# Attention ahead of two feed-forward layers, rebuilt: a pair's heads in the two partition halves, splitting on GpSimd, one PSUM bank and one copy for a step's transposes, the inverse widened in another form

**Trace summary.** How to read it: one execution, slowest core, us unless ns; L and a number is a source line. 1 busy time by engine, 2 the same in 40 slices (tenths; PEclk the granted TensorE clock), 3 DMA queues, 4 the chain that set the end, 5 groups by cost and what they waited for, 6 DMA issues and landing times.

```text
span 667.9 us, 9785 instructions
## 1 busy us (share of the span) xinstructions
PE 641.1 (96%) x3264; PEld 522.2 (78%) x3264; DVE 286.0 (43%) x695; ACT 246.6 (37%) x574; POOL 155.3 (23%) x94
## 2 busy tenths in 40 slices
PE   3888899999999999999999999999999999999997
PEld 3666667778888888888888888888888888888885
DVE  6999988752222332223333364222332222422222
ACT  5676666764442332223222242222322223322221
POOL 6555454215441000000366665000000000000000
PEclk9999888999999999999999999999999999999999
DMA  8343431203221000000022221000010000010001
GB/s 313 148 155 123 149 116 55 86 4 124 95 94 64 0 1 1 0 1 0 31 94 94 94 86 41 0 1 1 0 64 0 1 1 0 9 54 0 0 0 63
DMA packets 12701, 36.16 MB, mean 54 GB/s; under 512 B 1408, under 2 KB 1920, under 8 KB 12672
## 3 DMA queue, kind: packets, MB, share of 16 engines
q1 hardware_dynamic: 12672, 35.79, 15.1%
HBM read 32.64 MB, written 3.15 MB: 54 GB/s over the span
## 4 chain that ended last, share of the span: by engine, by line
PE 91%; DVE 5%; issue 2%; ACT 1%; DMA 0%; POOL 0%; SPq 0%; DVEq 0%; ACTq 0%
PE psum L805 13%; PE psum L806 13%; PE psum L807 13%; PE psum L836 7%; PE psum L838 7%; PE psum L835 7%; PE psum L834 7%; PE psum L839 6%; PE psum L840 6%; PE psum L786 4%; PE psum L745 3%; PE psum L766 3%; DVE denominator L627 2%; PE psum L775 2%; PE psum L762 1%
## 5 line engine op out<-in xcount | busy, mean ns | idle before, releaser
L702 DVE TENSOR_TENSOR gated_split<-gated,gated_split 128x512 fp32r<-128x512 f32 x96 | 74.8, 780 | 182.1 <-ACT gated_split L556 182.1
L805 PE MATMUL psum<-x_split,weights 128*128 128x512 f32 x384 | 149.8, 390 | 0.0
L807 PE MATMUL psum<-x_split,weights 128*128 128x512 f32 x384 | 149.6, 390 | 0.0
L806 PE MATMUL psum<-x_split,weights 128*128 128x512 f32 x384 | 149.6, 390 | 0.0
L556 ACT ACTIVATE gated_split<-gated 128x512 fp32r<-128x512 f32 x96 | 60.7, 632 | 191.3 <-PE psum L840 95.7
L444 POOL TENSOR_TENSOR weights<-stage,weights 128x1024 f32 x28 | 70.8, 2527 | 58.3 <-ACT weights L562 55.4
L805 PEld LDWEIGHTS psum<-x_split,weights 128*128 128x128 f32 x384 | 72.1, 188 | 15.0 <-issue 0.2
L807 PEld LDWEIGHTS psum<-x_split,weights 128*128 128x128 f32 x384 | 72.1, 188 | 15.0
L806 PEld LDWEIGHTS psum<-x_split,weights 128*128 128x128 f32 x384 | 72.2, 188 | 14.9
L838 PE MATMUL psum<-weights,gated_split 128*128 128x512 f32 x192 | 74.9, 390 | 0.8 <-DVE gated_split L702 0.8
L840 PE MATMUL psum<-weights,gated_split 128*128 128x512 f32 x192 | 74.8, 390 | 0.0
(11 more groups left out here) (61 smaller groups left out, 795.9 us busy)
## 6 DMA issues: line engine op xcount, KB each, us to landing
stage<-w SPq DMA_DIRECT2D x32, 512.0 KB, 3.2
k_raw<-kT SPq DMA_DIRECT2D x14, 392.0 KB, 4.7
q_raw<-qT SPq DMA_DIRECT2D x14, 384.0 KB, 5.1
values<-v_keys SPq DMA_DIRECT2D x8, 384.0 KB, 3.0
out<-y_stage SPq DMA_DIRECT2D x12, 256.0 KB, 2.1
k_raw<-kT SPq DMA_DIRECT2D x2, 264.0 KB, 3.5
q_raw<-qT SPq DMA_DIRECT2D x2, 256.0 KB, 4.2
k_raw<-kT SPq DMA_DIRECT2D x2, 128.0 KB, 2.1
```

The lines of the kernel that those rows point to most:

```text
L702: dve.tensor_tensor(gated_split[:, f % 2, 1, :], gated[:, f % 2, :], gated_split[:, f % 2, 0, :].bitcast(F32), ALU.subtract).then_inc(g_re ...
L805: pe.matmul(h, w_high_d, x_split[:, 0, d, :], start=d == 0, stop=False)
L806: pe.matmul(h, w_high_d, x_split[:, 1, d, :], start=False, stop=False)
L807: last = pe.matmul(h, w_low_d, x_split[:, 0, d, :], start=False, stop=d == DB - 1)
```

**Starting point.**

| | us |
|---|---|
| median of 3 runs | 671.95 (669.7, 671.95, 672.34) |
| the profiled execution: span, first to last instruction | 667.9 |
| its own time beyond that | not given apart; the three runs lie 1.8 to 4.4 above the span |
| TensorE busy in the span | 641.1 (96%) |
| VectorE, ScalarE, GpSimd busy | 286.0, 246.6, 155.3 |
| share of TensorE in the chain that ended last | 91%; VectorE 5%, waits for nothing visible 2% |

**Task.**

```python
scores = (1 / sqrt(64)) * q @ k.T
keep = (key < n_sink) | ((rel >= 0) & (rel < window))     # n_sink 4, window 128
a = softmax(where(keep, scores, -1e9)); x = a @ v          # heads side by side: 1536 x 512
h = x @ w_in;  x = (h * clip(h + 3, 0, 6) / 6) @ w_out
h = x @ w_in2; y = (h * sigmoid(1.702 * h)) @ w_out2
```

**Patch.** For these sizes `kernel` now builds another function, `local_sink_attention_and_two_ffns`; the layers' part of it is as before. In the attention:

- One tile per pair holds keys (784 columns) and queries (768): head 0 in partitions 0 to 63, head 1 in 64 to 127 (`raw`, `high`, `low`, 1552 columns). Host arrays lose the doubled features, and a pair is one transfer.
- Scores of a head are three matmuls over 64 rows (high by high, query high by key low, query low by key high), the two heads in turn, in different banks.
- GpSimd rounds and splits the next pair (one cast, four subtractions of 388 columns), and rounds the early weights, which ScalarE did.
- Probabilities stand with the two heads interleaved, so that mask and exp step over every second word, and so do the transposes that read them.
- A step's whole transposes of both heads go to one bank, and one copy of up to 512 columns empties it: ScalarE for even steps, VectorE for odd ones. The eight sink columns of both heads are one transpose, beside the inverse's, and one copy (`sides`) takes both: VectorE for even steps, ScalarE for odd ones. With the lags (3 and 4), VectorE does both copies of an even step s and none in an odd one.
- The sinks' product takes all 128 rows against `sink_values`, zero but for eight rows.
- Denominators and widening are scalar operations with an accumulator output that nobody reads.

```diff
+        raw = [attn(f"raw{b}", [P, QK], F32) for b in range(2)]
+        high = [attn(f"high{b}", [P, QK], F32R) for b in range(2)]
+        low = [attn(f"low{b}", [P, QK], F32R) for b in range(2)]
...
+        probs = attn("probs", [P, PROBS_RING, WMAX, 2], F32)
+        probs_T = attn("probs_T", [P, 2, 2, 2 * P], F32)
+        sides = attn("sides", [P, 2, 2 * P], F32)
...
+        def transposed_at(k, n):
+            return psum[:, 4 + k % 2, :].rearrange("p (h c) -> p h c", h=2)[:, :, 0:n]
+        def sides_at(k, lo, hi):
+            return psum[:, 6 + k % 2, P + lo:P + hi]
...
+            def load_pair(it, b):
+                n = 2 * it + b
+                if due(4 * n - 6):
+                    sp.wait_ge(qk_split, 4 * n - 6)
+                if isinstance(n, int) and n == 2:
+                    sp.wait_ge(first_split, 2)
+                sp.dma_start(raw[b][:, :], qk[b, bass.ds(it, 1), :, :].rearrange("a d s -> (a d) s")
+                             ).then_inc(raw_loaded[b], 16)
...
+            for i, (at, end) in enumerate(((FIRST, KC), (KC + FIRST, QK))):
+                pool.wait_ge(rest_rounded, i + 1)
+                pool.tensor_tensor(low[0][:, at:end], raw[0][:, at:end], high[0][:, at:end].bitcast(F32), ALU.subtract
+                                   ).then_inc(qk_split, 1)
...
+            def split_next_pair(it, k):
+                b, i = PAIR(k), BLOCK(k)
+                n = 2 * it + b
+                if i == 5 or (isinstance(n, int) and n == 2 * HEAD_PAIRS - 1):
+                    return
+                if i == 0:
+                    pool.wait_ge(raw_loaded[1 - b], 16 * it + 16)
+                    if due(n):
+                        pool.wait_ge(scores_ready, 2 * NB * n)
+                    pool.sem_inc(round_begun, 1)
+                    pool.tensor_copy(high[1 - b][:, :], raw[1 - b][:, :]).then_inc(qk_rounded, 1)
+                else:
+                    part = slice((i - 1) * (QK // 4), i * (QK // 4))
+                    pool.wait_ge(qk_rounded, n + 1)
+                    pool.tensor_tensor(low[1 - b][:, part], raw[1 - b][:, part], high[1 - b][:, part].bitcast(F32),
+                                       ALU.subtract).then_inc(qk_split, 1)
+            def early_weights(it, k):
+                at = it * (2 * HALF)
+                if k == NB - 1:
+                    pool.wait_ge(w_loaded[0], 16 * it + 16)
+                    pool.tensor_copy(weights[:, bass.ds(at, HALF)], stage[:, 0, :]).then_inc(w_early, 1)
+                elif k == BODY - 1:
+                    pool.wait_ge(w_early, it + 1)
+                    pool.tensor_tensor(weights[:, bass.ds(at + HALF, HALF)], stage[:, 0, :],
+                                       weights[:, bass.ds(at, HALF)].bitcast(F32), ALU.subtract).then_inc(w_ready, 1)
...
+                    tile = probs[:, k % PROBS_RING, 0:WIDTH[BLOCK(k)], h]
...
+                dve.tensor_tensor_reduce(out=probs[:, k % PROBS_RING, 0:WIDTH[i], h], in0=scores_at(k, h, 0, WIDTH[i]),
...
+            def denominators(it, k):
+                s = steps(it, k)
+                dve.wait_ge(exps_ready, 2 * s + 2)
+                if due(s - 1):
+                    dve.wait_ge(widened, s - 1)
+                dve.tensor_scalar(denominator[:, k % 2, :], total[:, k % PROBS_RING, :], 1e-9, None, op0=ALU.add,
+                                  op1=ALU.add, accum_out=unused[:, 0:1]).then_inc(denominators_ready, 1)
+            def invert(it, k):
+                dve.wait_ge(denominators_ready, steps(it, k) + 1)
+                dve.reciprocal(denominator[:, k % 2, :], denominator[:, k % 2, :]).then_inc(inverted, 1)
+            def widen(it, k):
+                s = steps(it, k)
+                dve.wait_ge(inverted, s + 1)
+                if due(s - 1):
+                    dve.wait_ge(sides_ready, s - 1)
+                dve.tensor_scalar(inverse[:, k % 2, :].rearrange("p (h d) -> p h d", h=2),
+                                  denominator[:, k % 2, :].unsqueeze(2).to_broadcast([P, 2, DH]), 0.0, None,
+                                  op0=ALU.add, op1=ALU.add, accum_out=unused[:, 1:2]).then_inc(widened, 1)
...
+            def transposed_to_sbuf(it, k):
+                if k % 2 == 0:
+                    return
+                n = len(WHOLE[BLOCK(k)]) * P
+                dve.wait_ge(transposed, steps(it, k) + 1)
+                if due(steps(it, k) - 1):
+                    dve.wait_ge(out_ready, steps(it, k) - 1)
+                dve.tensor_copy(probs_T[:, 1, :, 0:n], transposed_at(k, n)).then_inc(T_copied[1], 1)
+            def sides_to_sbuf(it, k):
+                if k % 2:
+                    return
+                dve.wait_ge(sides_ready, steps(it, k) + 1)
+                if due(steps(it, k) - 1):
+                    dve.wait_ge(out_ready, steps(it, k) - 1)
+                at = 0 if CUT[BLOCK(k)] else P
+                dve.tensor_copy(sides[:, k % 2, at:2 * P], sides_at(k, at, 2 * P)).then_inc(sides_copied[0], 1)
...
+            pipelined(dve, [(X_LAG, normalise), (2, denominators), (S_COPY_LAG, sides_to_sbuf),
+                            (T_LAG, transposed_to_sbuf), (0, lambda it, k: mask(0, it, k)), (2, invert),
+                            (0, lambda it, k: mask(1, it, k)), (W_LAG, widen)], peel_last=True,
...
+                terms = ((high, high), (high, low), (low, high))
+                for first, n_keys, column in RUNS[i]:
+                    for t, (q_part, k_part) in enumerate(terms):
+                        for h in range(2):
+                            last = pe.matmul(scores_at(k, h, column, column + n_keys), queries(q_part, b, h, i),
+                                             keys(k_part, b, h, first, first + n_keys), start=t == 0, stop=t == 2)
+                            if t == 2:
+                                last.then_inc(scores_ready, 1)
...
+                if due(of_parity(it, k)):
+                    pe.wait_ge(T_copied[k % 2], of_parity(it, k))
+                for h in range(2):
+                    pe.wait_ge(exps_ready, 2 * steps(it, k) + h + 1)
+                    for j, (_, _, column) in enumerate(WHOLE[BLOCK(k)]):
+                        last = pe.transpose(transposed_at(k, 2 * P)[:, h, j * P:(j + 1) * P],
+                                            probs[:, k % PROBS_RING, column:column + P, h], identity[:, :])
+                last.then_inc(transposed, 1)
+            def side_transposes(it, k):
+                if isinstance(it, int) and steps(it, k) == 0:
+                    pe.wait_ge(sides_cleared, 2)
+                pe.wait_ge(widened, steps(it, k) + 1)
+                if due(steps(it, k) - 1):
+                    pe.wait_ge(x_copied, steps(it, k) - 1)
+                if CUT[BLOCK(k)]:
+                    pe.transpose(psum[0:2 * SINKS, 6 + k % 2, P:2 * P],
+                                 probs[:, k % PROBS_RING, P:P + SINKS, :].rearrange("p s h -> p (s h)"), identity[:, :])
+                pe.transpose(sides_at(k, P, 2 * P), inverse[:, k % 2, :], identity[:, :]).then_inc(sides_ready, 1)
...
+                pe.wait_ge(T_copied[k % 2], of_parity(it, k) + 1)
+                pe.wait_ge(sides_copied[k % 2], of_parity(it, k) + 1)
+                if i == 0:
+                    pe.wait_ge(v_loaded[b], 32 * (it + k // BODY) + 32)
+                parts = [(values[b][:, first // P, :], probs_T[:, k % 2, :, j * P:(j + 1) * P])
+                         for j, (first, _, _) in enumerate(WHOLE[i])]
+                for j, (value, prob) in enumerate(parts):
+                    for h in range(2):
+                        last = pe.matmul(psum[h * DH:(h + 1) * DH, 6 + k % 2, 0:P], value[:, h * DH:(h + 1) * DH],
+                                         prob[:, h, :], start=j == 0, stop=j == len(parts) - 1 and not CUT[i])
+                if CUT[i]:
+                    for h in range(2):
+                        last = pe.matmul(psum[h * DH:(h + 1) * DH, 6 + k % 2, 0:P], sink_values[b][:, h * DH:(h + 1) * DH],
+                                         sides[:, k % 2, 0:P], start=False, stop=True)
+                last.then_inc(out_ready, 1)
...
+            pipelined(pe, [(0, scores), (V_LAG, values_product), (S_LAG, side_transposes), (P_LAG, transposes)],
+                      between=first_up)
...
+    def sinks_of_pair(a, sinks):
+        a = a.reshape(batch, heads // 2, 2, seq, dh)
+        laid = np.zeros((batch, heads // 2, sinks, 2, 2, dh), a.dtype)
+        for h in range(2):
+            laid[:, :, :, h, h, :] = a[:, :, h, 0:sinks, :]
+        return laid.reshape(batch, heads // 2, 2 * sinks, 2 * dh)
...
+            "qk": np.ascontiguousarray(np.concatenate([by_pair(k)[..., key_columns], by_pair(q)], axis=3)),
+            "v_keys": keys_first(v), "v_sinks": sinks_of_pair(v, segs[-1][-1][1]),
...
+    build = local_sink_attention_and_two_ffns if local else sink_attention_and_two_ffns
+    build(nc, *args, out, n_sink, window)
```

535 lines of the change are left out of this document (529 added, 6 removed).

**After the run.** Run time went down by 4.9%.

The changed kernel takes 638.5 us (median of 4 runs, 637.8 to 639.2), the kernel before 672.1 (median of 4, 669.7 to 673.3): 0.951 of the time, 95% interval 0.949 to 0.954. The profiled execution took 639.2 us, its span is 637.2 (before 667.9).

The account below looks back on a forecast made before the run. VectorE, held up by GpSimd for about 31 us, was taken to bound the attention. Attention from 128.5 to 99 us plus 1.5 at the start saves 31: span 667.9 to 637, median 641; range 633 to 656, 8 in 10.

Parts of the forecast that it names:

- The accumulator form does not wait: VectorE's addition and widening: with an accumulator output they never wait for GpSimd, so 31 us of stalls go.
- A step of 2.13 us: TensorE's attention step: scores 0.51, values 0.81, inverse 0.26, cut transpose 0.11, whole transposes 0.44, against 2.35 before.
- Rival 2: Score matmuls in the two row halves do not overlap: 0.36 a step more, 16 us, 657 us; chance 0.07.
- Rival 1: Stepping over every second word costs VectorE 0.28 us per mask, 3 to 13 us in all, say 650; chance 0.17.
- rival 4: TensorE's clock granted for less of the attention; half at the lower level costs 46 us, 687, slower than before; chance 0.04.
- The wait for the last copy: TensorE's transposes wait for the copy of two steps before, not the last, removing the wait seen at 96.03 us.
- The start: Third-step scores wait for GpSimd's first-pair subtraction; less splitting and half the bytes bring them 1 to 2 us earlier, 1.5 taken.
- a loss of 29 us: Old attention, 128.5 us against 99 by TensorE's chain at full clock; about the 31 us that VectorE stands still.
- The 6 us chosen for losses: Added to the new attention's 93 us for pipeline losses at fill, drain, first steps of pairs and alternation.
- Some 0.5 us are left: Slack before the values product after the side copy's 0.42 us, so TensorE should not wait for that copy.
- The alternation of VectorE's even and odd steps: VectorE has 2.2 us in even steps and 1.1 in odd; mostly hidden, otherwise up to 4 us in all.
- The gap of 4.0 us from span to median: The median of runs lies 4.0 above the profiled span, so a span of 637 becomes a median of 641 us.

Follow-up runs that it names:

- e1: The kernel before, with only its 1e-9 addition and its widening given the form with an unused accumulator output: 646.7 us.
- e2: The changed kernel with the addition and the widening put back to the plain scalar addition and copy: 652.2 us.
- e5: The changed kernel with each head's probabilities in adjacent words again instead of every second word: 637.7 us.
- e9: The changed kernel with head 1's score matmuls reading head 0's operands, so all six lie in one half of the partitions: 658.4 us.
- e7: The changed kernel with a step's transposes also waiting for the copy of the step before: 638.4 us.
- e8: The changed kernel with all side copies (sinks' probabilities and inverse) on ScalarE, none on VectorE: 634.4 us.
- e4: The changed kernel with side copies changed over, ScalarE for even steps and VectorE for odd ones: 639.8 us.
- e6: The changed kernel with the rounding casts of the next pair's keys and queries back on VectorE, in two pieces: 641.7 us.
- e3: The changed kernel with the three score matmuls of head 0 placed before the three of head 1 in the program: 638.5 us.

**Why the prediction was right, and where it was not.**

**Right.** The forecast was a span of 637 and a median of 641; they are 637.2 and 638.5.

- The accumulator form does not wait: shown by e1 and e2, and by itself worth 25 of the 33.6 us. This was the step that the forecast rested on.
- A step of 2.13 us: 2.14 on the chain. Its parts are off by hundredths, and these cancel: scores 0.55 for 0.51, whole transposes 0.47 for 0.44 (the words two apart, e5), the two side transposes 0.31 for 0.37, values 0.81 as worked out.
- Rival 2's price, 0.36 a step if the halves did not overlap, is what e9 measures: 0.91 - 0.55.
- Rival 1's stride costs VectorE nothing (e5); rival 4's clock stays at 1.00 from 20 us on.
- The wait for the last copy is gone, as the prediction said, but in the changed kernel that is worth nothing (e7).
- The start: 1.7 us earlier (8.17 for the earlier trace rows's 9.90), 1.5 taken.

**Off in size, and in part by luck.**

- *A miscount.* From the earlier trace rows I took 24 `up` matmuls out of the attention before 143.70 us. Only one product's 12 lie ahead of it (from 139.74 on), so 2.8 us and not 5.3 had to go: the old attention took 131.0 us, not 128.5. The new one takes (112.90 - 8.17) - 2.8 = 101.9 us, not 99. Both ends were short by nearly the same, and the difference held: 131.0 - 101.9 + 1.7 = 30.8, by spans 30.7.
- *The loss is not the stalls.* I set a loss of 29 us beside 31 us in which VectorE stands still, and took them for one thing. The loss is 131.0 - 99 = 32, and on TensorE it is made of 15.1 us of idle time, some 11.7 us of lower clock (an estimate, above), and half pace in the first steps. The runs of the kernel before show the clock's part too: their spans go from 664.4 us at a mean granted clock of 0.992 to 673.4 at 0.970. The stalls are behind the idle time and the lower clock, for e1 has 4.5 us and 1.00, but that the two sums agree is chance.
- *The 6 us chosen for losses* are 8.9 (101.9 - 93). A pair costs TensorE 11.81 (e8) and not 11.6, 1.7 us in eight. The waits for the side copy are 3.2. And from 8.17 to 18.2 us TensorE works at half pace: the chain's pieces in these 10.1 us take 5.6 at later prices, so it costs 4.4. I had not counted it; in the trace of before, four score matmuls take 0.87 us at 17.00 against 0.48. These three make 9.3, a little over the 8.9; fill and drain are not told apart here.
- *"Some 0.5 us are left"* for the side copy was wrong in its working: I let the copy start as soon as its transpose was done, and left out that it stands in VectorE's order behind the masks, widening, normalising and addition. e8 shows what it cost: 3 us by the profiled executions, 4 by the medians.
- *The alternation of VectorE's even and odd steps* was feared for up to 4 us. Evened out (e4) it brings nothing.
- *The gap of 4.0 us from span to median* made 641 out of 637. It set the median of all runs beside the span of one quick run: that run itself lies 1.8 above its span (669.7 - 667.9), the changed kernel's profiled one 2.0, and its median 1.3 above the same span. This is the whole of the 2.5 us by which the forecast missed.

**Where the 30.7 us of span went.** The attention from the third step's scores to the first `up` matmul, in us:

| kernel | third step | first up | between | TensorE idle in it | granted clock in it |
|---|---|---|---|---|---|
| before | 9.90 | 139.74 | 129.8 | 15.1 | 0.91 |
| e1 before + accumulator forms | 11.49 | 117.56 | 106.1 | 4.5 | 1.00 |
| e2 after, plain forms | 8.21 | 122.14 | 113.9 | 15.0 | 0.99 |
| changed | 8.17 | 109.14 | 101.0 | 3.3 | 1.00 |
| e8 after, side copies on ScalarE | 8.30 | 106.24 | 97.9 | 0.4 | 1.00 |

Between the two points the accumulator form alone takes 23.8 us out of the kernel before, in idle time and clock. e1's third step is late only because its first keys landed at 8.91 us instead of 5.90, which its edit does not touch. The rest of the rebuilding gives 5.1 us more in the attention and 1.7 at the start. Of the 5.1, e6 prices the casts' move at 3. The shorter step on TensorE shows on the chain, 2.14 us for 2.35, and was worked out at 0.8 us a pair, but it has no experiment of its own, since e9 undoes only the side-by-side running; part of what it saves goes into the new wait for the side copy, so that a pair takes 12.27 us where e1 has 12.50. The gain is thus not mainly one of fewer bytes or fewer matmuls: three quarters of it is an instruction form.

**What to carry to other kernels.**

Look at the longest and the median of small instructions, not at the mean: a 128x2 addition that takes 0.16 us in most cases and 1.8 in some is waiting for another engine, and the time line of that engine names the moment when it ends. Where GpSimd works beside VectorE, give plain SBUF copies and scalar operations an accumulator output, and try it alone before rebuilding anything (an addition and a spreading copy were tried here, rounding casts were not). Idle time can cost twice: in the kernel before the granted clock fell with it, in e2 hardly, so compare the granted clock of two kernels before adding up waits. A copy on which the next product waits belongs on the engine that has nothing waiting in front of it; changing its turn on the same engine did nothing.

**What the runs showed of the hardware.**

- A plain VectorE copy or scalar operation between SBUF tiles ended within 0.1 us of GpSimd's running instruction (e2: copies at 33.15 and 52.82 us against 33.07 and 52.73; its longest addition, 2.25 us, at 96.59 against 96.57); with an accumulator output the same work never took over 288 ns. The form has a price: the widening's median is 280 ns for 223, and a second instruction of some 80 ns reads the accumulator.
- TensorE ran score matmuls of two partition halves together that were three apart in the program (e3), as fast as neighbours: 0.56 and 0.55 us for six, against 0.91 in one half (e9). The Trainium skill, "TensorE: Matmul & The Clock Gate", Part 3, says that matmuls start and end strictly in program order; the records of e3 don't agree, and neither does the time.
- Every second fp32 word cost VectorE's mask nothing (418 and 418 ns for 260 columns), ScalarE's exponential 30 ns, and a transpose some 8 ns.
- At the start TensorE worked without a gap at half pace, while the clock column showed 1.00: until 18.2 us in the changed kernel's profiled execution, 12.0 in e3's, some 26 in e9's. In these executions durations, not that column, told the level in the first microseconds, and where it ended 6 us earlier, in e3, the attention was 2.0 us shorter at equal work (98.96 us from the third step to the first `up`, against 100.97).
